# Attention with memory and a top-1 mixture of experts: the four experts least used by the first batch on tiles of 64 tokens, in fp32 from unsplit weights

## The diff under test

The experts are ranked by their count in the first batch. The four most used take the even places in the order and keep the large tiles of 128 tokens with split weights, of which there is now one set. The four least used take the odd places and work on tiles of 64 tokens with plain fp32 products on unsplit weights, which have two buffers; the left and the right half of the output columns go to the two halves of the partitions of a PSUM bank. The pieces of the next large expert are split beside the first tile of the small one (0 to 3) and beside its own first tile (4 to 7). A small expert's lane is found by doubling its count (`r_times`, `s_times`), and the table of slots has 44 columns in place of 26 behind the first three. Some routing tiles are placed in memory that other tiles have left. Cut to its core:

```diff
-    ET = N // P + E - 1 + EARLY_TILES
+    ET = N // TL + E - 1 + EARLY_TILES
...
-    w_hi1 = [sb(f"w_hi1{n}", [P, KD, 1024], f32r) for n in range(2)]
-    w_lo1 = [sb(f"w_lo1{n}", [P, KD, 1024], f32r) for n in range(2)]
-    w_hi, w_lo = (w_hi0, w_hi1), (w_lo0, w_lo1)
+    w_hi, w_lo = w_hi0, w_lo0
+    w_small = [[sb(f"w_small{u}{n}", [P, KD, 1024]) for n in range(2)] for u in range(2)]
+    x_small = sb("x_small", [P, KD, TL])
+    hid_small = sb("hid_small", [P, KF, TL])
...
+            def load_small(e):
+                u = e // 2 % 2
+                x = expert_at(e)
+                sp.dma_start(w_small[u][0][:, :, :], w1[x, :, :].rearrange("(n r) f -> r n f", r=P)).then_inc(ld_small[u][0], 16)
+                sp.dma_start(w_small[u][1][:, :, :].rearrange("r m (n d) -> r (m n) d", n=2),
+                             w2[x, :, :].rearrange("(n r) d -> r n d", r=P)).then_inc(ld_small[u][1], 16)
+            def load_expert(e):
                 x = expert_at(e)
                 for k in range(PC):
-                    split_wait(sp, e - 1, k)
+                    sp.wait_ge(lo_done, split_no(e - 2, k))
                     load_piece(e, x, k)
 
-            experts(sp, load_expert)
+            sp.wait_ge(slots_done, 1)
+            load_small(1)
+            load_small(3)
+            load_expert(4)
+            sp.wait_ge(small_free, 1)
+            load_small(5)
+            load_expert(6)
+            sp.wait_ge(small_free, 2)
+            load_small(7)
...
-                    nc.gpsimd.tensor_scalar(r_lanes[:, t, :], iota_f[:, :], r_lane[:, t:t + 1], None, ALU.is_equal).then_inc(lanes_done, 1)
+                    nc.gpsimd.tensor_scalar(r_lanes[:, t, :], iota_f[:, :], r_times[:, t:t + 1], r_lane[:, t:t + 1],
+                                            ALU.mult, ALU.is_equal).then_inc(lanes_done, 1)
...
+            def small_result(at, dst):
+                for q in range(2):
+                    half = slice(q * TL, (q + 1) * TL)
+                    last = nc.scalar.activation(x_ring[0:TL, at, q * 256:(q + 1) * 256], dst[half, 0:256], ACT.Copy,
+                                                scale=x_ring[half, at, DM:DM + 1])
+                last.then_inc(y_done, 1)
...
+                    if first and e > 0:
+                        high(e, 4)
+                        high(e, 5)
 
                     act.wait_ge(hidT_lo[0], t + 1)
                     act.wait_ge(y_mm, t)
                     nc.scalar.activation(halves(hid_hi[:, 4:8, :]), HIDDEN_HALVES[1], ACT.Copy).then_inc(hidT_hi, 1)
-                    ahead(6, 7)
-                    result(t - 1)
-                return tile
+                    result(t - 1, first and e > 0)
+                    if first and e > 0:
+                        act.sem_inc(small_free, 1)
+                        high(e, 6)
+                        high(e, 7)
...
+                def small_tile(t, first):
+                    ahead = lambda *ks: [high(e + 1, k) for k in ks] if first and e < E - 1 else None
+                    ahead(0)
+                    act.wait_ge(hid_mm, 2 * t + 2)
+                    nc.scalar.activation(hid[0:TL, 0:512], S3[0:TL, 0:512], ACT.Relu).then_inc(relu_act, 1)
+                    ahead(1, 2)
+                    next_high(t)
+                    act.wait_ge(hid_turned, 2 * t + 2)
+                    act.wait_ge(y_half, t)
+                    nc.scalar.activation(hid_small[:, 0:4, :], TPB_ps[:, 0, 0:4 * TL], ACT.Copy).then_inc(hidT_hi, 1)
+                    act.wait_ge(y_mm, t)
+                    nc.scalar.activation(hid_small[:, 4:8, :], TPB_ps[:, 1, 0:4 * TL], ACT.Copy).then_inc(hidT_hi, 1)
+                    result(t - 1, not first)
+                    ahead(3)
+                return small_tile if small(e) else tile
...
+                link(V.scalar_tensor_tensor(s_key[:, :], s_cnt[:, :], float(E), desc[:, :], ALU.mult, ALU.add))
+                link(V.tensor_tensor(s_above[:, :, :], s_key[:, None, :].broadcast_to([P, E, E]),
+                                     s_key[:, :, None].broadcast_to([P, E, E]), ALU.is_gt))
+                link(V.tensor_reduce(s_rank[:, :], s_above[:, :, :], AX.X, ALU.add))
...
+            def experts_in_order():
+                link(V.tensor_scalar(s_less[:, 0, :], s_rank[:, :], E / 2 - 0.5, -float(E - 1), ALU.is_ge, ALU.mult))
+                link(V.scalar_tensor_tensor(turn_of[:, 0:E], s_rank[:, :], 2.0, s_less[:, 0, :], ALU.mult, ALU.add))
+                link(V.tensor_tensor(s_at[:, 0, :, :], turn_of[:, None, 0:E].broadcast_to([P, E, E]),
+                                     iota_f[:, 0:E, None].broadcast_to([P, E, E]), ALU.is_equal))
+                link(V.tensor_tensor(s_at[:, 1, :, :], s_at[:, 0, :, :], iota_f[:, None, 0:E].broadcast_to([P, E, E]), ALU.mult))
+                link(V.tensor_reduce(expert_f[:, :], s_at[:, 1, :, :], AX.X, ALU.add))
+                V.tensor_copy(expert_i[:, :], expert_f[:, :]).then_inc(order_done, 1)
...
+            def times(b):
+                ts = tiles_of(b)
+                link(V.tensor_tensor(r_hot_times[:, ts, :], hot[:, ts, :], s_times[:, None, :].broadcast_to([P, TPB, E]), ALU.mult))
+                return V.tensor_reduce(r_times[:, ts], r_hot_times[:, ts, :], AX.X, ALU.add)
...
+                link(V.tensor_tensor(s_lanes[:, :], counts(LAST), s_times[:, :], ALU.mult))
...
+                    V.tensor_copy(x_small[:, :, :], STK[:, 0, 0:KD * TL].rearrange("r (c s) -> r c s", s=TL)).then_inc(xT_small, 1)
...
+                    next_rows_apart(t)
+                    second_relu(t)
+                    next_halves(t)
+                    half_parts(0, t)
+                    if first:
+                        low(e, 4)
+                    half_parts(1, t)
+                    if first:
+                        for k in (5, 6, 7):
+                            low(e, k)
...
+                def small_tile(t, first):
+                    ahead = lambda *ks: [low(e + 1, k) for k in ks] if first and e < E - 1 else None
+                    next_rows_apart(t)
                     ahead(0)
-                    second_relu(t)
+                    V.tensor_copy(x_ring[TL:P, ring(t), DM:DM + 1], x_ring[0:TL, ring(t), DM:DM + 1])
+                    dve.wait_ge(hid_mm, 2 * t + 2)
+                    V.tensor_scalar(hid[TL:P, 0:512], S3[TL:P, 0:512], 0.0, None, ALU.max).then_inc(relu_dve, 1)
                     ahead(1, 2)
                     next_halves(t)
+                    dve.wait_ge(hidT_hi, 2 * t + 2)
+                    dve.sem_inc(hidT_lo[0], 1)
+                    dve.sem_inc(hidT_lo[1], 1)
                     ahead(3)
-                    half_parts(0, t)
-                    ahead(4)
-                    half_parts(1, t)
-                    ahead(5, 6, 7)
-                return tile
+                return small_tile if small(e) else tile
...
+            def small_first_layer(t, e, first):
+                u = e // 2 % 2
+                if first:
+                    pe.wait_ge(ld_small[u][0], 16 * (e // 4 + 1))
+                for s in (relu_act, relu_dve):
+                    pe.wait_ge(s, t)
+                for c in range(KD):
+                    for q in range(2):
+                        last = mm(S3[q * TL:(q + 1) * TL, 0:512], x_small[:, c, :], w_small[u][0][:, c, q * 512:(q + 1) * 512], c == 0, c == KD - 1)
+                last.then_inc(hid_mm, 2)
+            def small_second_layer(n, cs, e, dst=O_ps):
+                u = e // 2 % 2
+                for c in cs:
+                    if c == 0:
+                        pe.wait_ge(ld_small[u][1], 16 * (e // 4 + 1))
+                        if dst is O_ps:
+                            pe.wait_ge(y_done, n)
+                    if c % 4 == 0:
+                        pe.wait_ge(hidT_lo[c // 4], n)
+                    for q in range(2):
+                        cols = slice(c % 2 * 512 + q * 256, c % 2 * 512 + (q + 1) * 256)
+                        last = mm(dst[q * TL:(q + 1) * TL, 0:256], hid_small[:, c, :], w_small[u][1][:, c // 2, cols], c == 0, c == KF - 1)
+                    if c == 3:
+                        last.then_inc(y_half, 1)
+                    elif c == KF - 1:
+                        last.then_inc(y_mm, 1)
...
-                    of, its = (e - 1, 1 - i) if first else (e, i)
                     pe.wait_ge(xT_lo, t)
-                    first_layer(t, 0, range(KD), i, e if first else None)
-                    first_layer(t, 1, range(KD), i)
-                    second_layer(t, (0, 1, 2), its, of)
+                    first_layer(t, 0, range(KD), e if first else None)
+                    first_layer(t, 1, range(KD))
+                    if first:
+                        small_second_layer(t, range(5), e - 1)
+                    else:
+                        second_layer(t, (0, 1, 2), e)
                     pe.wait_ge(cur_done, t + 1)
                     turn_halves(t, x_cur)
```

(111 more changed lines are left out.)

150 lines of the change are left out of this document (56 added, 94 removed).

## The program it belongs to

```python
def _attn_ref(q, k, v, M_prev, z_prev, beta):          # B, H, S, D = 4, 8, 576, 64
    scores = scale * np.matmul(q, k.transpose(0, 1, 3, 2))      # causal mask, softmax -> a
    local = np.matmul(a, v)
    q_p = phi(q)                                        # where(x > 0, x, exp(x) - 1) + 1
    mem_out = einsum('bhsd,bhde->bhse', q_p, M_prev) / (einsum('bhsd,bhd->bhs', q_p, z_prev)[..., None] + 1e-06)
    g = 1.0 / (1.0 + np.exp(-beta))[None, :, None, None]
    return g * mem_out + (1 - g) * local

def _moe_ref(x, w_gate, w_output_gate, w1, w2):         # x: the above as 2304 tokens x 512; E = 8, F = 1024
    logits = x @ w_gate
    e_idx = np.argmax(logits, axis=1)
    gate_w = softmax(logits)[np.arange(N), e_idx]
    eom = 1.0 / (1.0 + np.exp(-(x @ w_output_gate)))
    for e in range(E):
        mask = e_idx == e
        h = np.maximum(x[mask] @ w1[e], 0.0)
        ye = h @ w2[e]
        out[mask] = gate_w[mask, None] * eom[mask, e, None] * ye
```

## Where the time went without the edit

| quantity | value |
|---|---|
| time, median of 3 runs | 463.44 us (462.97 to 463.45) |
| span of the profiled execution | 462.2 us |
| TensorE (PE) busy | 453.9 us, 98% of the span |
| VectorE (DVE) / ScalarE (ACT) / GpSimd (POOL) busy | 303.8 / 276.9 / 195.3 us |
| chain that ended last | PE 97%, ACT 1%, issue 1% |
| granted TensorE clock | 9 tenths or more in all 40 slices |
| DMA | 64.09 MB, mean 139 GB/s |
| scatters to `out` (one for each tile of 128) | 23 |
| table of slots on VectorE, 26 columns (L1177, L1179) | 520 elements 0.70 us, 1,040 elements 1.24 us |
| last lane product on VectorE ends / first product of the late table on PE starts | 197.6 us / 198.3 us |

### Profiler output for the unedited kernel

The page is one execution under the profiler, slowest core; times in us unless marked ns, Lnnn a source line. Parts: engine busy times, 40 slices in busy tenths (PEclk is TensorE's granted clock), DMA queues, the critical chain, the costliest instruction groups (busy, mean ns, idle before and its releaser), DMA issues.

```text
span 462.2 us, 11671 instructions
## 1 busy us (share of the span) xinstructions
PE 453.9 (98%) x4252; PEld 355.9 (77%) x4252; DVE 303.8 (66%) x780; ACT 276.9 (60%) x622; POOL 195.3 (42%) x192
## 2 busy tenths in 40 slices
PE   8999999999999999999999999999999999999995
PEld 6677777677777777787888888888888888888884
DVE  4889898989999997877222399222237957952220
ACT  5889988999999875344222577222237837832221
POOL 7567776769889846251222111221111312221111
PEclk9999999999999999999999999999999999999999
DMA  7234433567544723647322279410117966600000
GB/s 232 83 113 143 134 105 106 191 200 221 194 119 143 239 58 98 210 124 272 129 69 69 72 242 342 171 38 13 46 48 236 326 238 193 223 1 23 23 24 37
DMA packets 44883, 64.09 MB, mean 139 GB/s; under 512 B 7198, under 2 KB 26142, under 8 KB 44832
## 3 DMA queue, kind: packets, MB, share of 16 engines
q1 hardware_dynamic: 40672, 53.81, 35.2%
q0 software_dynamic: 4160, 9.60, 6.5%
HBM read 56.77 MB, written 10.90 MB: 146 GB/s over the span
## 4 chain that ended last, share of the span: by engine, by line
PE 97%; ACT 1%; issue 1%; DVE 0%; another core or an unknown queue 0%; POOL 0%; ACTq 0%; POOLq 0%; DVEq 0%
PE S L1469 23%; PE S L1652 19%; PE S L1653 18%; PE S L1654 18%; PE STK L1469 4%; PE TP_ps L1469 4%; PE TP_ps L1465 3%; PE TP_ps L1692 2%; PE STK L1465 2%; PE STK L1687 2%; PE S L1465 1%; ACT w_hi0b L778 0%; PE TP_ps L1675 0%; DVE probs L970 0%
## 5 line engine op out<-in xcount | busy, mean ns | idle before, releaser
L749 ACT ACTIVATE probs<-probs,neg_max 128x128 f32<-128x128 f32 (+2 forms) x144 | 82.8, 582 | 5.1 <-DVE neg_max L970 4.5
L695 POOL DMA_INDIRECT out<-x_ring,slot_tok_i x23 | 26.9, 1171 | 134.9 <-ACT x_ring L835 102.9
L1652 PE MATMUL S<-w_hi,x_hi 128*128 128x512 f32 x180 | 70.2, 390 | 0.0
L1654 PE MATMUL S<-w_hi,x_lo 128*128 128x512 f32 x180 | 70.1, 389 | 0.0
L1653 PE MATMUL S<-w_lo,x_hi 128*128 128x512 f32 x180 | 70.0, 389 | 0.0
L618 POOL DMA_INDIRECT x_ring<-x_tokens,slot_tok_i x29 | 32.0, 1105 | 85.2 <-DMA out<-x_ring,slot_tok_i 67.9
L1469 PE MATMUL S<-k_pair,q_pair 64*128 64x256 f32 (+5 forms) x384 | 64.3, 442 | 0.0
L1652 PE MATMUL S<-w_hi0b,hid_hi 128*128 128x512 f32 x152 | 61.7, 406 | 0.0
L970 DVE CUSTOM_DVE_ANT_0 probs<-S,mask 128x128 f32<-128x128 f32 (+3 forms) x128 | 55.1, 487 | 6.8 <-PE S L1469 6.3
L1653 PE MATMUL S<-w_lo0b,hid_hi 128*128 128x512 f32 x152 | 59.4, 391 | 0.0
L1654 PE MATMUL S<-w_hi0b,hid_lo 128*128 128x512 f32 x152 | 59.2, 389 | 0.0
(11 more groups left out here) (230 smaller groups left out, 875.9 us busy)
## 6 DMA issues: line engine op xcount, KB each, us to landing
w_raw<-in_moe_w SPq DMA_DIRECT2D x60, 512.0 KB, 5.3
q_pair<-in_qt SPq DMA_DIRECT2D x15, 288.0 KB, 2.9
k_pair<-in_kt SPq DMA_DIRECT2D x15, 288.0 KB, 3.4
v_nat<-in_v SPq DMA_DIRECT2D x16, 256.0 KB, 3.5
x_tokens<-x_out SPq DMA_DIRECT2D x16, 256.0 KB, 2.4
x_ring<-in_moe_w SPq DMA_DIRECT2D x2, 512.0 KB, 4.9
m_aug<-in_m_aug SPq DMA_DIRECT2D x1, 648.0 KB, 6.6
m_turned<-in_m_t SPq DMA_DIRECT2D x1, 512.0 KB, 3.6
```

Source lines behind the costliest of these rows:

```text
L695: nc.gpsimd.indirect_dma_start(out=out[:, :], out_offset=bass.IndirectOffsetOnAxis(ap=slot_tok_i[:, t:t + 1], axis=0), in_=x_ring[:, t % X ...
L749: last = nc.scalar.activation(pr, pr, ACT.Exp, bias=neg_max[:, slot, h:h + 1], scale=-1.0, accum_out=sums[g % 2][:, at, 0:1])
L1652: T.matmul(dst, hi, part(i, k)[:, cols], start=first, stop=False)
L1654: return T.matmul(dst, lo, part(i, k)[:, cols], start=False, stop=last)
```

## Expected

The prediction took TensorE to bound the end: 8 us removed by small tiles, less about 5.5 us given back in waits, table and routing, leaves 2.5 us gained. It expected 461.0 us, within 455.0 to 466.0.

## Measured

Run time went up by 1.2%.

The changed kernel takes 469.3 us (median of 4 runs, 467.03 to 469.75) against 463.34 us beside it: the ratio is 1.012, with a 95% interval from 1.010 to 1.014. It is slower by 6.0 us by the medians and by 5.7 us by the spans of the profiled executions, where a time of 461.0 us was forecast. The four runs of the changed kernel lie 2.7 us apart, so what a single edit takes off it is known to about 1 us.

The account below looks back on a forecast made before the run.

Parts of the forecast that it names:

- a wait of 0.8 us: End of the kernel: the small hidden copy waits for the product before, costing about 0.8 us.
- slack inside every tile: Expert stage: TensorE never idles from the opening tiles on, while ScalarE and VectorE have slack inside a tile; no size given.
- the wider table: Table of slots, 26 to 44 columns: 1.3 us more VectorE against 0.8 us slack; with longer routing, 1 to 2 us.
- 1.5 us twice: Slot of a one-tile small expert: the fourth piece's split comes late, so the next first layer waits about 1.5 us, twice.
- the prediction's slow side, 466 us: Strongest case for slower: longer routing chains hold the attention stage and transitions cost more, giving 466 us.
- transitions of 3 us each: Part of the slow case, in the expert stage: the transitions cost 3 us each.
- a longer attention stage: Part of the slow case: longer chains in the routing hold the fully busy attention stage; no separate size given.
- A small tile's price: TensorE, expert stage: 7.15 us of products plus some 0.8 of transposes, about 8.0 against 12.0 us.
- The number of tiles: Expert stage: one-tile experts of about 34, 15, 1 and 122 tokens; four large tiles become five small, 8 us removed.
- the fast side, at 457 us: If the first batch ranks the 158-token expert among the small: 18 large and six small tiles, 457 us.
- the prediction's own sum: Whole kernel: 8 us removed from TensorE, about 5.5 us given back, 2.5 us gained, so 461.0 us.

## Looking back

### Why the prediction was wrong

The forecast was 461.0 us, faster, within 455.0 to 466.0; the kernel took 469.3 us, slower than before by about 6 us (5.7 by the spans). Two steps of the prediction failed above all: it put the end of the kernel at nothing but a wait of 0.8 us, where the end grew by 5.6 us, and it gave VectorE slack inside every tile, where the lack of it behind one expert cost 4.3 us.

**The main cause of the slowdown is the end.** GpSimd fills the ring of eight buffers by gathering tile t + 8 behind the scatter of tile t as long as the table of slots has such a column. The table had 29 columns and got 47, since tiles of 64 tokens could be more, while there are only 24 tiles. So behind the scatters of the last two tiles come gathers of nothing, each holding GpSimd's chain for some 3 us; from the last product to the end it takes 10.4 us, before it was 4.8. With the old bound put on these gathers alone, the changed kernel took 464.1 us, level with the kernel before (ratio 1.0012, 0.9993 to 1.0031). The prediction read the wider table as work for VectorE and never asked what else used its width. The wait that it did see at the end, 0.8 us for the small hidden copy, was there, 0.6 us.

**What the prediction called slack in VectorE wasn't, behind a large expert with a single tile.** All eight pieces of a large expert's weights must be split in two neighbouring slots, into one set of buffers where there were two. For each piece VectorE computes a low part in 1.22 us. Where a single large tile stands between two small ones, four such parts stand ahead of a ReLU that TensorE waits for: 2.67 us idle, and then the granted clock has a mean of 0.57 over 4 us, so that 15 products take 5.1 and not 3.5 us. In all 2.7 + 1.6 = 4.3 us, for which the sum had no term. With these pieces split earlier and the ReLU put first, the wait fell to 0.95 us and the products behind it took 3.5 us; the kernel took 466.7 us.

**The waits where large and small tiles meet were foreseen in kind.** The fourth piece of the next large expert's weights is split behind the result of the tile before; the prediction gave 1.5 us twice (its own terms add up to 1.4). It is 1.22 us three times (3.7 us), since each of the three small experts ahead of a large one has a single tile, and the one with several comes last. With that piece split earlier the kernel took 465.2 us, 4.1 less. So the prediction's slow side, 466 us, was also set by the wrong things: it held transitions of 3 us each and a longer attention stage, but a transition is 1.2 us, and the attention ends 0.3 us later, within its spread.

**A small tile's price was right.** It was put at 8.0 us of TensorE (7.15 of products and 0.8 of transposes) against 12.0 for a large one; a slot of small products alone measures 8.00 us (7.4 and 0.6) against 11.99. The fp32 products on two column halves run at the same time: 2,048 columns for each half in 3.49 us.

**The number of tiles was wrong, by luck to the good side, and didn't decide it.** The prediction took the sizes from the bytes of the scatters (about 34, 15, 1 and 122 tokens) and assumed that the first batch ranks experts as all the tokens do. It doesn't. Counted from the inputs, the eight experts have 834, 680, 465, 155, 120, 36, 12 and 2 tokens, and in the first batch 441, 1, 61, 0, 73, 0, 0 and 0: the one with 155 became small (three small tiles), the one with 120 became large (one tile). The trace shows just this order, 7, 1, 4 and 6 large tiles and 1, 1, 1 and 3 small ones behind them. So there are 18 large and six small tiles and not 19 and five. That saves 12 us and not 8, and it also makes the large expert of a single tile, which costs the 4.3 us above. The tile counts were named as the fast side, at 457 us. With the ranking forced to 19 large and five small tiles the kernel took 470.0 us, so the tile counts were not the error that turned the sign.

**The wider table's own cost was right in size.** 1.3 us more of VectorE against 0.8 us of slack was put down as 1 to 2 us with the routing. The trace has 1.1 us more in the two products of the table and 0.3 us more in the lanes; TensorE waits 0.7 us for it and has 0.3 us of wider products, and the first tile behind the three opening ones (tile 3) starts 1.4 us later.

The ledger, from the profiled executions: tile 3 starts 1.4 us later. From there to the last product the slots save 12.0 us (five of 12.0 gone, six of 8.0 for them, counting from 23 large tiles). Waits take back 3.7, 2.7 and 0.6 us and the low clock 1.6. That would leave 242.1 us of the 245.5 us that this stretch took before; it takes 244.2, so about 2 us more are lost, in part in mixed slots (a small and a large one in a pair take 10.02 and 11.61 less 1.22 us of wait, 20.4 in place of 20.0); no run took these apart, and their cause stays open. The end takes 5.6 us. In all 1.4 - 1.3 + 5.6 = 5.7 us, and the spans differ by 5.7. Against the prediction's own sum, the end is 5.6 us that it lacked, the expert of a single tile 4.3, the open rest 2.1 and the third transition 0.7, and 4.0 us were saved that it had not counted on; this is the miss of 8.3 us but for some tenths.

With the three losses removed together the kernel took 456.2 us, and with two more small waits removed 455.0 us, 8.2 us under the kernel before. The idea of the change pays; what was given back lay outside the products.

### What to carry to other kernels

When a change raises an upper bound (of tiles, slots, columns), look for every loop and every guard that uses it: work on entries that don't exist cost TensorE no wait in the middle here, and its full latency at the end, so read the chain behind the last product before you sum up. Where shorter tiles replace longer ones, TensorE's saving is easily priced, but the work beside them (here the splitting of weights) must fit the shorter slot, above all in the shortest sequence that the data can make, one tile of one expert between two others. Where a decision rests on a sample, such as the first batch, don't assume that it ranks as the whole does.

### What the runs showed of the hardware that was not expected

An indirect gather of a tile in which no slot has a token still holds its chain as a transfer does: 1.02 us on GpSimd and 2.1 us more until the next scatter may start. An idle time of TensorE of 2.67 us was followed by products 0.43 us apart for 3.1 us, and likewise in the run with the fourth piece split earlier (2.66 us idle) and in the one without the empty gathers (2.67 us idle); after idle times of 0.95 us (once) and 1.2 us (three times) none of this was seen.
